# A retention, expert and feed-forward kernel: later slab loads, four row buffers, and unread TensorE products at the start and in the routing tail

## The chip, the core and the metric

The kernel runs on one core of one Trainium2 chip. The metric is the device time of one execution in microseconds; smaller is better. Before the change the median of three runs is 537.09 us (535.66 to 537.17).

## What is computed

Three stages follow each other, all in float32 (B=2, H=8 heads, S=768, head size D=64; N = 1536 tokens of width 512; E=8 experts).

```
state = gamma[h] * state + outer(k[t], v[t]);  y[t] = (q[t] @ state) / sqrt(D)      # per batch and head
x = y as N rows of 512
logits = x @ w_gate;  e = argmax(logits);  g = softmax(logits)[e]
slot = how many earlier tokens chose e;  kept if slot < capacity
x[i] = g * (relu(x[i] @ w1[e]) @ w2[e])   # 0 where the token was not kept
h = relu(x @ w_in);  out = (h * h) @ w_out
```

The recurrence is done in chunks of 128 tokens: masked scores inside a chunk, and a state carried from chunk to chunk.

## The kernel before

**Attention and routing loop.** Twelve tiles of 128 tokens (two batches of six chunks), t = 0 to 11. For a tile, PE makes the scores (`scores`, L981), products with the carried state (`from_state`, L989), products with the masked scores (`from_chunk`, L998) and the new state (`add_state`, L1008). The routing of the tile before is put between them: `route` (L1019 gate products, L1025 transposes to rows), `logits` (L1031), `rank_rows` (L1042, L1043) and `first_rows` (L1050). The last tile's routing stands behind the loop, then the count of the experts' tokens (L1075) and `transpose_slots` (L1084), which transposes the gathered rows of the first expert block. The order on each engine is the order in which the Python code writes it; engines meet at semaphores alone.

**Engines beside PE.** DVE masks scores (L719), makes xT (`keep_y`, L752), chooses experts and ranks tokens (L726 to L747), and after the loop computes the plan of expert blocks (L786 to L821). ACT scales q (`scale_q`, L511), copies the state (L520) and copies routing results out of PSUM (`copy_rows`: parts L526, rows L530). POOL scales v (`scale_v`, L427), writes slots by an indirect DMA (L436) and gathers rows for an expert block (L443). The first gather waits for all row stores.

**Loads.** SP's queue loads q, k, v tiles into three buffers each (`load_kq` L342, `load_kv` L347; 512 KB each, 256 KB for the last chunk of a batch) three tiles ahead: behind the scores of tile t it issues the first load of tile t+3, then `send_rows(t-1)` (L352), which stores 256 KB of finished rows, then the second load. Each of these waits in order on SP. The first four weight slabs (1 MB each) are loaded from ACT's queue (`load_slab`, L533) in tiles 2 to 5. ACT rounds slabs 0 and 1 to `w_hi` in halves in tiles 6 to 9 (L559), and DVE takes the rest into `w_lo` by quarters (`split_first`, L710): quarters 0 to 3 in tiles 7 to 10, quarters 4 to 7 behind the plan.

**Row buffers.** `x_rows` has two buffers. From tile 2 on, ACT waits for the store of two tiles ago before it copies the next rows.

**Expert blocks and the second layer.** Blocks of 232 slots loop over experts (L335, L337), then four groups of 512 tokens go through the second layer (L315). Both keep PE's products in a high and a low part.

Of the kernel before, what the change touches and what calls it, by code (L numbers as in the profile page):

```python
# [88 lines left out]
def build(nc, tiles_in, slabs, w_gate, consts, capacity, out, B, H, S, D, E):  # L89
# [22 lines left out]
    with ExitStack() as ctx:  # L112
        def sb(name, shape, dt):
            return ctx.enter_context(nc.sbuf_tensor(name, shape, dt))
# [73 lines left out]
        q_dec = [out_rows[:, i, :].rearrange("p (r t) -> p r t", r=NP) for i in range(2)]  # L188
        state = sb("state", [P, NP, P], F32)
        xT = sb("xT", [P, NP, P], F32)  # L190
        x_rows = sb("x_rows", [P, 2, DM], F32)


        parts = sb("parts", [P, P], F32)
# [64 lines left out]
        slot_ready = sem("slot_ready")  # L259
        picked_summed = sem("picked_summed")  # L260
        carrier = sem("carrier")
        row_sent = [sem(f"row_sent{i}") for i in range(2)]
        token_sent = sem("token_sent")
        count_ready = sem("count_ready")
        plan_ready = sem("plan_ready")
# [73 lines left out]
        @block.sync  # L339
        def _(sp):  # L340
            def load_kq(t):
                sp.dma_start(kq_in[t % 3], tiles_in[t * P:(t + 1) * P, 0:2 * BANK]).then_inc(kq_landed[t % 3], 16)  # L342

            def load_kv(t):

                a = BANK if chunk(t) == C - 1 else 0
                sp.dma_start(y_sorted[:, 4 * BANK * (t % 3) + 2 * BANK + a:4 * BANK * (t % 3 + 1)],  # L347
                             tiles_in[t * P:(t + 1) * P, 2 * BANK + a:4 * BANK]).then_inc(kv_landed[t % 3], 16)

            def send_rows(t):  # L350
                sp.wait_ge(rows_copied, t + 1)
                sp.dma_start(x_all[t * P:(t + 1) * P, :], x_rows[:, t % 2, :]).then_inc(row_sent[t % 2], 16)  # L352

            load_kq(0)
            sp.dma_start(cst[:, 0:first], consts[:, 0:first]).then_inc(causal_landed, 16)
            sp.dma_start(v_rows[0], tiles_in[0:P, 3 * BANK:4 * BANK]).then_inc(kv_landed[0], 16)
            sp.dma_start(k_rows[0], tiles_in[0:P, 2 * BANK:3 * BANK]).then_inc(first_k_landed, 16)
            load_kq(1)
            sp.dma_start(cst[:, first:], consts[:, first:]).then_inc(const_landed, 16)
            sp.dma_start(wg[:, :, :].rearrange("p k e -> p (k e)"), w_gate).then_inc(const_landed, 16)  # L360
            sp.dma_start(cap_i[:, :], capacity).then_inc(const_landed, 16)
            load_kv(1)
            load_kq(2)
            load_kv(2)
            sp.wait_ge(const_ready, 1)
            sp.dma_start(slot_token.rearrange("(p r) o -> p (r o)", p=P), zero_i[:, :]).then_inc(table_zero, 16)
            for t in range(NT):
                if t + 3 < NT:
                    sp.wait_ge(scores_ready, t + 1)
                    load_kq(t + 3)  # L370
                if t:
                    send_rows(t - 1)
                if t + 3 < NT:
                    if chunk(t) < C - 1:
                        sp.wait_ge(state_ready, to_state(t))
                    else:
                        sp.wait_ge(y_ready, t + 1)
                    load_kv(t + 3)
            send_rows(NT - 1)
            sp.wait_ge(token_sent, 16 * NT)  # L380
            sp.wait_ge(plan_ready, 1)
            nb = sp.value_load(n_blocks[0:1, 0:1], min_val=E, max_val=NPLAN - 1)
            last_i = sp.value_load(n_blocks[0:1, 1:2], min_val=E - 1, max_val=NPLAN - 2)
            with sp.Fori(0, last_i) as i:
                slab = sp.value_load(plan[0:1, PLAN_SLAB, ds(i + 1, 1)], min_val=0, max_val=MOE_SLABS)
                row = sp.value_load(plan[0:1, PLAN_ROW, ds(i + 1, 1)], min_val=0, max_val=(E - 1) * N + MORE * BLOCK)
                sp.wait_ge(xt_ready, 2 * i + 2)
                sp.sem_inc(carrier, 1)
                for r in range(2):
                    sp.dma_start(row_next[:, r:r + 1], slot_token[ds(row + r * P, P), :]).then_inc(row_next_landed, 16)  # L390
                for j in range(RING):
                    sp.wait_ge(split_done, RING * i + j + 1)
                    sp.dma_start(stage[:, j, :], slabs[ds((slab + j) * P, P), :]).then_inc(slab_landed[j], 16)

            for j in range(RING):
                at = (MOE_SLABS + j) * P
                sp.wait_ge(split_done, RING * last_i + j + 1)
                sp.dma_start(stage[:, j, :], slabs[at:at + P, :]).then_inc(slab_landed[j], 16)

            sp.wait_ge(record_sent, 16 * NT)  # L400
            sp.dma_start(rec_sorted[:, :, :], records.rearrange("(a p) c -> p a c", p=P)).then_inc(record_landed, 16)
            with sp.Fori(0, NG) as g:
                def load(n):
                    sp.wait_ge(split_done, nb * RING + g * 2 * RING + n + 1)
                    at = MOE_SLABS + (n + RING) % (2 * RING)
                    sp.dma_start(stage[:, n % RING, :], slabs[at * P:(at + 1) * P, :]
                                 ).then_inc(slab_landed[n % RING], 16)
                for n in range(RING):
                    load(n)
                with sp.If(g < NG - 1):  # L410
                    for n in range(RING, 2 * RING):
                        load(n)

        @block.gpsimd
        def _(pool):
# [39 lines left out]
                if t >= 2:  # L455
                    scatter(t - 2)
            scatter(NT - 2)
            for i in range(2):
                pool.wait_ge(row_sent[i], 16 * NT // 2)
            pool.wait_ge(row_first_ready, 1)  # L460
            gather()
            scatter(NT - 1)
# [37 lines left out]
        def _(act):  # L500
# [20 lines left out]
                                         ).then_inc(state_copied, 1)  # L521

            def copy_rows(t):
                i = t % 2
                act.wait_ge(parts_ready, t + 1)
                nc.scalar.activation(parts[:, :], ps_parts, ACT.Copy).then_inc(parts_copied, 1)  # L526
                if t >= 2:
                    act.wait_ge(row_sent[i], 16 * (t // 2))
                act.wait_ge(rows_ready, t + 1)
                nc.scalar.activation(x_rows[:, i, :], ps_rows, ACT.Copy).then_inc(rows_copied, 1)  # L530

# [14 lines left out]
            for t in range(NT):  # L546
                if chunk(t):
                    copy_state(t)
                if 2 <= t < 6:
                    load_slab(t - 2)  # L550
                if t:
                    copy_rows(t - 1)
                if t and t + 1 < NT and chunk(t + 1):
                    scale_q(t + 1)
                if 6 <= t < 10:

                    j, half = (t - 6) // 2, slice(t % 2 * SLAB // 2, (t % 2 + 1) * SLAB // 2)
                    act.wait_ge(slab_landed[j], 16)
                    nc.scalar.activation(w_hi[:, j, half], stage[:, j, half], ACT.Copy).then_inc(first_hi, 1)  # L559
            copy_rows(NT - 1)  # L560
# [129 lines left out]
        def _(dve):  # L690
# [64 lines left out]
            for t in range(NT):  # L755
                mask(t)
                if t == 0:
                    dve.wait_ge(const_landed, 48)
                    nc.vector.tensor_copy(cap_f[:, :], cap_i[:, :])
                    nc.vector.tensor_copy(token_i[:, :], const("token"))  # L760
                    nc.vector.tensor_copy(pair[:, :, :].rearrange("p t a -> p (t a)"), const("pair"))
                    nc.vector.tensor_scalar(picked[:, :], const("iota_e"), float(N // P), None, ALU.mult)
                if t:
                    choose(t - 1)
                if 7 <= t < 11:
                    split_first(t - 7)
                keep_y(t)
                if t:
                    rank_tile(t - 1)
                    hot_slots(t - 1)  # L770
# [195 lines left out]
        def _(pe):  # L966
# [79 lines left out]
            def first_rows(t):  # L1046
# [5 lines left out]
                                            skip_group_check=True)  # L1052
                return done

            for t in range(NT):
                scores(t)
                if t >= 2:
                    first_rows(t - 2)
                if t:
                    route(t - 1)  # L1060
                    logits(t - 1)
                if chunk(t):
                    from_state(t)
                from_chunk(t)
                if t:
                    rank_rows(t - 1)
                if chunk(t) < C - 1:
                    add_state(t)
            route(NT - 1)
            first_rows(NT - 2)  # L1070
            logits(NT - 1)
            rank_rows(NT - 1)
            first_rows(NT - 1).then_inc(first_ready, 1)
            pe.wait_ge(picked_summed, NT)
            nc.tensor.matmul(ps_count, ones[:, :], picked[:, :], start=True, stop=True).then_inc(count_ready, 1)  # L1075

            def transpose_slots(n):
# [3 lines left out]
                for r in range(2):  # L1081
# [2 lines left out]
                        done = nc.tensor.transpose(ps_xt[:, r, k, :], slot_rows[:, r, k * P:(k + 1) * P], ident)  # L1084
                    done.then_inc(xt_ready, 1)

            transpose_slots(1)
            pe.wait_ge(plan_ready, 1)
            nb = pe.value_load(n_blocks[0:1, 0:1], min_val=E, max_val=NPLAN - 1)
            last_i = pe.value_load(n_blocks[0:1, 1:2], min_val=E - 1, max_val=NPLAN - 2)  # L1090
# [142 lines left out]
```

## Time and profile before

| | |
|---|---|
| Median of three runs | 537.09 us |
| The profiled execution | 535.09 us |
| Its span | 533.3 us (1.8 us of the execution lie around it) |
| PE busy | 501.1 us, 94% |
| DVE, ACT, POOL busy | 284.6, 269.4, 135.9 us |
| Mean TensorE clock granted | 0.972 |
| HBM | 154 GB/s over the span |

The span is what the trace covers; all times "at" some microsecond count from its start. Busy time counts an engine's instructions; the chain of waits is followed back from the last instruction, at each step to what released it. The granted clock is 1.00 for TensorE's 2.4 GHz and 0.50 for 1.2 GHz.

### The profile page before, as it was taken

Reading aid. Unit: us, or ns where it says so; the run is one execution under the profiler, and the core shown is the slowest. Engines: PE = TensorE matmul, PEld = TensorE weight load, DVE = VectorE, ACT = ScalarE, POOL = GpSimd, SP = SyncE. Lnnn points to the kernel's source line nnn. Section 1 sums busy time; section 2 is a strip of 40 time slices with the busy share of each in tenths; the row PEclk is TensorE's granted clock in tenths of the full one; section 3 lists DMA queues with packets and bytes.
Section 4 is the critical chain, followed back from the end, with each engine's and each line's share of the span. In section 5 each row is a group of like instructions: output and inputs, shape, how many; then the busy total and the mean of one; then the engine's idle time right before and its main releaser. Section 6 shows DMA issues by size and latency. Waiting matters only on the chain.

```text
span 533.3 us, 8803 instructions
## 1 busy us (share of the span) xinstructions
PE 501.1 (94%) x3081; PEld 432.8 (81%) x3081; DVE 284.6 (53%) x519; ACT 269.4 (51%) x426; POOL 135.9 (25%) x123
## 2 busy tenths in 40 slices
PE   5987955999999999999999999999999999999993
PEld 5876844999999999999888888888888888888882
DVE  3664876788678777887753423426234334343111
ACT  3535664666677567676673334544434337343211
POOL 1314322210110100371051222253222235122212
PEclk9997985999999999999999999999999999999997
DMA  8999712674664765758623322226221232200002
GB/s 289 348 328 313 186 61 63 253 277 162 270 237 134 266 224 201 275 103 290 240 87 151 111 110 95 81 79 234 81 79 79 84 133 98 79 0 0 0 0 79
DMA packets 20708, 82.36 MB, mean 154 GB/s; under 512 B 6608, under 2 KB 6864, under 8 KB 13520
## 3 DMA queue, kind: packets, MB, share of 16 engines
q1 hardware_dynamic: 17104, 70.54, 38.5%
q0 software_dynamic: 3008, 7.36, 3.8%
q10 hardware_dynamic: 576, 4.19, 2.6%
q8 instruction: 12, 0.20, 0.2%
q14 instruction: 8, 0.07, 0.1%
HBM read 75.72 MB, written 6.36 MB: 154 GB/s over the span
## 4 chain that ended last, share of the span: by engine, by line
PE 88%; issue 5%; DVE 2%; DMA 1%; POOL 1%; ACT 1%; DVEq 0%; POOLq 0%; ACTq 0%
PE ps L315 48%; PE ps L335 20%; PE ps L337 10%; PE ps L998 2%; PE ps L981 2%; PE ps L1084 1%; PE ps L989 1%; PE ps L1008 1%; PE ps L1025 1%; DMA y_sorted<-tiles_in 1%; DMA slot_rows<-x_all,row_block 1%; ACT w_hi L536 1%; PE ps L1019 1%; POOL out L493 1%; POOL y_sorted L427 0%
## 5 line engine op out<-in xcount | busy, mean ns | idle before, releaser
L315 PE MATMUL ps<-w_hi,h_split 128*128 128x512 f32 x384 | 125.1, 389 | 0.0
L703 DVE TENSOR_TENSOR w_lo<-stage,w_hi 128x2048 fp32r<-128x2048 f32 x46 | 104.6, 2288 | 33.1 <-ACT w_hi L536 33.1
L315 PE MATMUL ps<-x_split,w_hi 128*128 128x512 f32 x384 | 118.3, 389 | 0.5 <-DVE x_split L924 0.5
L488 POOL TENSOR_TENSOR square<-relu 128x512 f32<-128x512 f32 x48 | 64.1, 1336 | 193.8 <-ACT relu L670 193.5
L536 ACT ACTIVATE w_hi<-stage 128x2048 fp32r<-128x2048 f32 x54 | 102.3, 1908 | 11.8 <-PE ps L315 11.8
L938 DVE TENSOR_TENSOR h_split<-square,h_split 128x512 fp32r<-128x512 f32 x48 | 33.2, 692 | 134.7 <-POOL square L488 134.7
L670 ACT ACTIVATE relu<-ps 128x512 f32<-128x512 f32 x48 | 28.6, 596 | 130.3 <-PE ps L315 130.3
L335 PE MATMUL ps<-x_split,w_hi 128*128 128x464 f32 x256 | 85.2, 386 | 1.3 <-DVE x_split L830 1.3
L315 PEld LDWEIGHTS ps<-x_split,w_hi 128*128 128x128 f32 x384 | 72.0, 188 | 15.7 <-DVE x_split L924 0.8
L315 PEld LDWEIGHTS ps<-w_hi,h_split 128*128 128x128 f32 x384 | 72.1, 188 | 15.1
L335 PE MATMUL ps<-h_split,w_hi 128*128 128x464 f32 x256 | 83.9, 380 | 0.3 <-DVE w_lo L703 0.3
L315 PE MATMUL ps<-x_split,w_lo 128*128 128x512 f32 x192 | 74.7, 389 | 0.0
L315 PE MATMUL ps<-w_lo,h_split 128*128 128x512 f32 x192 | 74.7, 389 | 0.0
L337 PE MATMUL ps<-x_split,w_lo 128*128 128x232 f32 x256 | 69.7, 272 | 0.0
L337 PE MATMUL ps<-h_split,w_lo 128*128 128x232 f32 x256 | 68.8, 269 | 0.0
L335 PEld LDWEIGHTS ps<-x_split,w_hi 128*128 128x128 f32 x256 | 49.2, 192 | 7.8 <-issue 1.7
L335 PEld LDWEIGHTS ps<-h_split,w_hi 128*128 128x128 f32 x256 | 48.0, 187 | 6.2 <-DVE w_lo L703 0.6
L337 PEld LDWEIGHTS ps<-x_split,w_lo 128*128 128x128 f32 x256 | 50.0, 195 | 0.0
L337 PEld LDWEIGHTS ps<-h_split,w_lo 128*128 128x128 f32 x256 | 48.8, 191 | 0.0
L315 PEld LDWEIGHTS ps<-x_split,w_lo 128*128 128x128 f32 x192 | 36.0, 188 | 7.5
L315 PEld LDWEIGHTS ps<-w_lo,h_split 128*128 128x128 f32 x192 | 36.0, 188 | 7.4
L869 DVE TENSOR_TENSOR relu<-ps,square 128x232 f32<-128x232 f32 x64 | 25.2, 395 | 23.0 <-ACT square L596 20.4
(126 smaller groups left out, 511.8 us busy)
## 6 DMA issues: line engine op xcount, KB each, us to landing
stage<-slabs SPq DMA_DIRECT2D x52, 1024.0 KB, 4.8
y_sorted<-tiles_in SPq DMA_DIRECT2D x21, 512.0 KB, 8.6
stage<-slabs ACTq DMA_DIRECT2D x4, 1024.0 KB, 11.1
x_all<-x_rows SPq DMA_DIRECT2D x12, 256.0 KB, 7.9
y_sorted<-tiles_in SPq DMA_DIRECT2D x4, 256.0 KB, 4.8
cst<-consts SPq DMA_DIRECT2D x1, 549.0 KB, 6.2
slot_rows<-x_all,row_block POOLq DMA_INDIRECT x16, 4.6
row_next<-slot_token SPq DMA_DIRECT2D x14, 0.5 KB, 2.4
```

Source lines behind the costliest of these rows:

```text
L315: done = nc.tensor.matmul(out_ap, w[a], x[b], start=first and n == 0, stop=last and n == 2)
L335: nc.tensor.matmul(bank[:, 0:2 * BLOCK].rearrange("p (c n) -> p c n", c=2), w[0], x, start=first, stop=False, skip_group_check=True)
L337: return nc.tensor.matmul(bank[:, 0:BLOCK], w[1], x[:, 0, :], start=False, stop=last, skip_group_check=True)
L488: nc.gpsimd.tensor_tensor(square[:, f % 2, :], relu[:, f % 2, :], relu[:, f % 2, :], ALU.mult).then_inc(f_square, 1)
L493: nc.gpsimd.indirect_dma_start(out=out, out_offset=bass.IndirectOffsetOnAxis(ap=rec_group[:, t, 0:1], axis=0), in_=out_rows[:, t, :], in_o ...
L536: return nc.scalar.activation(w_hi[:, j, :], stage[:, j, :], ACT.Copy)
L670: nc.scalar.activation(relu[:, f % 2, :], ps[:, f % UP, :], ACT.Relu).then_inc(f_relu, 1)
L703: nc.vector.tensor_tensor(w_lo[:, j, :], stage[:, j, :], w_hi[:, j, :].bitcast(F32), ALU.subtract).then_inc(split_done, 1)
L869: nc.vector.tensor_tensor(hidden[:, f % 4, :], ps[:, f % UP, 0:BLOCK], part[:, f % 4, :], ALU.add).then_inc(h_summed, 1)
L938: nc.vector.tensor_tensor(h_lo[:, f % 4, :], square[:, f % 2, :], h_hi[:, f % 4, :].bitcast(F32), ALU.subtract).then_inc(f_h_ready, 1)
L981: done = nc.tensor.matmul(ps_scores[:, hp, r, :], kT_in[t % 3][lo:hi, r, :], q[lo:hi, r, :], start=True, stop=True)
L998: done = nc.tensor.matmul(ps_y[lo:hi, r, :], v_dec[t % 2][:, r * P + lo:r * P + hi], attn[:, hp, r, :], start=chunk(t) == 0 and r == 0, st ...
```

## The change

- `x_rows` gets four buffers and four semaphores in place of two; ACT waits from tile 4 on, for the store of four tiles ago.
- ACT issues the loads of slabs 0 to 3 in tiles 5, 7, 9 and 10 (were 2, 3, 4, 5).
- ACT's four half-slab copies to `w_hi` stand in tiles 7, 8, 10 and 11 (were 6 to 9). DVE's quarters 0 to 3 stand in tiles 8 to 11 (were 7 to 10).
- Ahead of the loop PE makes 32 products of 128x128 bf16 ones, in a bank that nobody has written yet and nobody reads before it is begun anew.
- Behind the loop PE makes products of `w_hi` with itself (128x128 by 128x512) into the first bank, which nobody reads: 3 before the last `route`, 5 after the last `logits`, 2 after the last `rank_rows`, 24 before the first `transpose_slots`, 2 after it. The first of them waits for `split_done` to be 1, which DVE's quarter 3 gives.

```diff
-        x_rows = sb("x_rows", [P, 2, DM], F32)
+        x_rows = sb("x_rows", [P, 4, DM], F32)
...
-        row_sent = [sem(f"row_sent{i}") for i in range(2)]
+        row_sent = [sem(f"row_sent{i}") for i in range(4)]
...
-                sp.dma_start(x_all[t * P:(t + 1) * P, :], x_rows[:, t % 2, :]).then_inc(row_sent[t % 2], 16)
+                sp.dma_start(x_all[t * P:(t + 1) * P, :], x_rows[:, t % 4, :]).then_inc(row_sent[t % 4], 16)
...
-            for i in range(2):
-                pool.wait_ge(row_sent[i], 16 * NT // 2)
+            for i in range(4):
+                pool.wait_ge(row_sent[i], 16 * NT // 4)
...
-                i = t % 2
+                i = t % 4
...
-                if t >= 2:
-                    act.wait_ge(row_sent[i], 16 * (t // 2))
+                if t >= 4:
+                    act.wait_ge(row_sent[i], 16 * (t // 4))
...
-                if 2 <= t < 6:
-                    load_slab(t - 2)
+                if t in (5, 7, 9, 10):
+                    load_slab((5, 7, 9, 10).index(t))
...
-                if 6 <= t < 10:
-
-                    j, half = (t - 6) // 2, slice(t % 2 * SLAB // 2, (t % 2 + 1) * SLAB // 2)
+                if t in (7, 8, 10, 11):
+
+                    n = (7, 8, 10, 11).index(t)
+                    j, half = n // 2, slice(n % 2 * SLAB // 2, (n % 2 + 1) * SLAB // 2)
...
-                if 7 <= t < 11:
-                    split_first(t - 7)
+                if t >= 8:
+                    split_first(t - 8)
...
+            pe.wait_ge(ones_ready, 1)
+            for _ in range(32):
+                nc.tensor.matmul(ps[:, 4, 0:P], ones[:, :], ones[:, :], start=True, stop=True)
             for t in range(NT):
                 scores(t)
...
+            def spin(n):
+
+                for _ in range(n):
+                    nc.tensor.matmul(ps[:, 0, :], w_hi[:, 0, 0:P], w_hi[:, 0, 0:BANK], start=True, stop=True)
+
+            pe.wait_ge(split_done, 1)
+            spin(3)
             route(NT - 1)
             first_rows(NT - 2)
             logits(NT - 1)
+            spin(5)
             rank_rows(NT - 1)
+            spin(2)
             first_rows(NT - 1).then_inc(first_ready, 1)
...
+            spin(24)
             transpose_slots(1)
+            spin(2)
             pe.wait_ge(plan_ready, 1)
```

## Rows read from the trace of the kernel before

**Rows 1.** The page: busy time, share of the span and instructions.

```profile
PE 501.1 (94%) x3081; PEld 432.8 (81%) x3081; DVE 284.6 (53%) x519; ACT 269.4 (51%) x426; POOL 135.9 (25%) x123
```

**Rows 2.** The chain that ended last, in order: start us, us, what.

```profile
14.21 1.02 PE ps L998 x16
15.37 0.61 PE ps L1008 x16
15.98 1.09 PE ps L981 x16
...
45.68 1.05 PE ps L1008 x16
46.73 2.01 PE ps L981 x16
...
262.78 257.33 PE ps L315 x1134
```

**Rows 3.** Timeline of PE, 24 to 50 us: start, us, line, idle before.

```profile
26.19 1.16 PE L981 MATMUL ps<-out_rows,y_sorted 64*128 64x128 f32 x16
33.14 1.16 PE L981 MATMUL ps<-out_rows,y_sorted 64*128 64x128 f32 x16 [1.18 <-ACT out_rows L511]
...
43.56 1.97 PE L998 MATMUL ps<-relu,y_sorted 128*64 128x128 f32 x16 [3.30 <-POOL y_sorted L427]
```

**Rows 4.** Waits, 0 to 80 us: total us, times, longest us.

```profile
POOL y_sorted L427 <- DMA y_sorted<-tiles_in: 44.1, 12, 7.1
...
ACT x_rows L530 <- DMA x_all<-x_rows: 11.7, 4, 4.5
```

**Rows 5.** Stretches: PE, PEld, DVE, ACT, POOL busy, then PEclk, DMA share, GB/s.

```profile
2.00:42.00 40.00, 32.92 (x432) 27.96 (x432) 21.76 (x89) 14.85 (x44) 9.38 (x9) 1.00 1.01 340
...
40.30:42.00 1.70, 0.00 (x0) 0.00 (x0) 0.86 (x6) 0.00 (x0) 0.00 (x0) 1.00 1.01 395
42.50:43.50 1.00, 0.00 (x0) 0.00 (x0) 0.00 (x0) 0.00 (x0) 1.00 (x1) 0.50 1.04 186
43.50:48.50 5.00, 4.94 (x50) 4.42 (x50) 1.67 (x6) 3.35 (x8) 3.11 (x4) 0.50 1.02 392
...
76.50:84.00 7.50, 0.24 (x3) 0.16 (x3) 6.64 (x29) 5.91 (x4) 2.47 (x3) 0.50 0.18 50
...
88.30:93.00 4.70, 4.64 (x15) 4.25 (x16) 2.80 (x16) 2.15 (x3) 0.12 (x1) 0.50 0.21 39
```

**Rows 6.** Slab issues on the page; landing times of the tile loads.

```profile
stage<-slabs ACTq DMA_DIRECT2D x4, 1024.0 KB, 11.1
...
DMA to landing us min/median/max: 4.0/8.6/16.3
```

**Rows 7.** Timelines of PE and DVE, the first 14 us.

```profile
4.73 2.08 PE L981 MATMUL ps<-y_sorted 64*128 64x128 f32 x16 [4.73 <-DMA y_sorted<-tiles_in]
...
12.00 0.43 PE L1019 MATMUL ps<-xT,wg 128*32 128x128 f32 x8
...
1.83 0.17 DVE L694 MEMSET ones<- 128x128 bf16 x1
...
10.38 0.15 DVE L759 CAST cap_f<-cap_i 128x1 f32<-128x1 int32 x1 [2.16 <-DMA cap_i<-capacity]
```

**Rows 8.** Timelines of PE and POOL, 68 to 90 us, the routing tail.

```profile
73.51 0.42 PE L1019 MATMUL ps<-xT,wg 128*32 128x128 f32 x8 [0.75 <-DVE xT L752]
...
75.94 0.17 PE L1042 MATMUL ps<-pick,before 128*128 128x8 bf16 x1 [1.16 <-DVE pick L733]
...
84.28 1.11 PE L1084 MATMUL ps<-cst,slot_rows 128*128 128x128 f32 x4 [7.19 <-DMA slot_rows<-x_all,row_block]
85.92 1.12 PE L1084 MATMUL ps<-cst,slot_rows 128*128 128x128 f32 x4 [0.52 <-DMA slot_rows<-x_all,row_block]
88.36 0.75 PE L335 MATMUL ps<-x_split,w_hi 128*128 128x464 f32 x1 [1.32 <-DVE x_split L830]
...
80.92 0.97 POOL L443 DMA_INDIRECT slot_rows<-x_all,row_block  x1 [5.56 <-DMA x_all<-x_rows]
```

## The prediction

> **What bounds the kernel now.** I read the page first: PE is busy for 94% of the span [rows 1], so time can only come from stretches in which PE idles or runs slowly. The chain of waits says where these are. From 262.78 us to the end it is one piece of 257.33 us of matmuls without a gap [rows 2], and the change touches nothing there. All that can move lies ahead of 88.36 us, where the first expert block starts. The timeline of PE shows three places.
>
> First, the attention loop. A tile costs PE about 5.1 us when nothing is late (starts at 15.98 and 26.19, two tiles apart) [rows 2, 3]. Tile 5 starts 6.95 us after tile 4, held by ACT's scaled q, and ahead of 43.56 us PE idles for 3.30 us for POOL's scaled v of tile 6 [rows 3]. The waits name the causes: POOL waits 44.1 us in all for loads of tiles, and ACT 11.7 us for the row stores, since it has only two row buffers [rows 4]. The DMA engines are full from 2 to 42 us, at 340 GB/s [rows 5], and the four slabs of 1 MB [rows 6] are loaded in that stretch.
>
> Second, TensorE's clock. It is at 1.00 (2.4 GHz) from 40.3 to 42 us, where PE is idle, and at 0.50 (1.2 GHz) for 43.5 to 48.5 us, where PE works densely [rows 5]. The same mixed pieces take 1.97, 1.05 and 2.01 us there, against 1.02, 0.61 and 1.09 us at full clock [rows 2, 3]. It is at 0.50 again from 76.5 us, in the sparse routing tail, and still from 88.3 to 93 us, when the first expert block has started [rows 5]. The first scores also take 2.08 us [rows 7], the low-clock duration, though the counter reads 1.00 there: the durations decide.
>
> Third, the routing tail: PE waits for short DVE and ACT steps, then for the gather of the first block's rows, which lands at 84.28 and 85.92 us [rows 8].
>
> **The change, part by part.** *Slabs later, four row buffers.* Each slab is issued from ACT's queue at tiles 5, 7, 9, 10 in place of 2 to 5. Work per tile on the DMA engines without slabs: two loads of 512 KB and a store of 256 KB, 1.31 MB in 5.1 us, 257 GB/s, against the 340 GB/s that they moved [rows 5]. So before tile 5 they keep up, and what disappears is: tile 5's delay, 6.95 - 5.1 = 1.8 us; the wait of 3.30 us; and, as PE then doesn't idle, the low clock behind it, (1.97 + 1.05 + 2.01) - (1.02 + 0.61 + 1.09) = 2.3 us [rows 2, 3]. Sum 7.4 us. Four row buffers take ACT's wait for stores away; it also held SP's queue, since SP waits for the copied rows ahead of its next load. If slabs alone moved, that cover would probably do too, so I give the buffers no term of their own.
>
> What is late next: in tiles 5 to 8 the DMA engines must move 4 x 1.31 + 2.1 = 7.3 MB in 20.5 us, 358 GB/s, over 340. The excess is 0.4 MB, 1.1 us of delay at 340 GB/s. A tile's load is issued two tiles, about 10 us, before its user needs it, and landed in 4.0 us at best, 8.6 us in the median of the congested kernel [rows 6], so I cost this at nothing; with the cover gone it would cost up to the old wait (rival B). Slabs 2 and 3 come when the last tile loads are issued and have over 25 us until the first block. ACT's copies of the first two slabs are the same four of half a slab, now at tiles 7, 8, 10, 11; DVE's quarters move one tile on, to 8 to 11. Both stand ahead of waits for PE in the tile loop, as they do now; the last DVE quarter stands ahead of the last tile's xT, in its wait for PE. Cost nothing.
>
> *Products ahead of the scores.* 32 bf16 products of 128 columns, from when the ones are written (1.83 + 0.17 = 2.0 us) [rows 7]. No row has this form. A 512-column product takes 257.33 us / 1152 = 0.223 us at full clock [rows 2], so I take 128 columns at half clock as 0.223 / 4 x 2 = 0.11 us, 3.6 us in all: scores go from 4.73 to about 5.6 us. If the weight loads did not overlap, they would add as much again, and scores would start near 9 us. In return the clock is up sooner: now the mix is at full speed only at tile 1's end. How much this can bring is capped by DVE: it waits for the last constants until 10.38 us and has about 1 us of work from there to the end of xT, so the first routing products come not before 11.4 us, against 12.00 us now [rows 7]. Most 0.6 us; I take 0.5 us, with -2.5 us as the other end, from the loads that don't overlap.
>
> *Products in the tail.* They read w_hi of slab 0, so they add a wait for its last DVE quarter, done before the last tile's xT. At 0.223 us each: 3 take 0.67 us, in a gap of 0.75 us ahead of 73.51; 5 take 1.12 us, in 1.16 us ahead of 75.94; 24 take 5.4 us in 7.19 us; the last 2 take 0.45 us in 1.32 us [rows 8]. The first two groups fit with under 0.1 us to spare, and routing, logits and rank stand behind them on PE: I charge 0.1 us, at most 0.4 us. The gather itself is issued at 80.92 us behind the last row store, which PE's filling can't hasten [rows 8].
>
> What the tail's products bring is the clock. Until about 82.4 us PE is now dense, so the fall ahead of 76.5 us doesn't come there. But then PE is idle until 84.28 us, 1.9 us, and up to 88.36 us it has only 1.1 + 1.1 us of transposes and 0.45 us of products. In the loop the clock fell after 1.7 to 2.2 us of idling from 40.3 us on, between 42 and 42.5 us [rows 5]. So I expect it to fall once more in this gap. It then rises again some 5 us after dense work starts (43.5 to 48.5 us low, 88.3 to 93 us low) [rows 5], and dense work now starts with the transposes near 85.9 us, not at 88.36. That leaves it low until about 91 us in place of just over 93: 2.3 us of low clock, worth half, 1.1 us. Ends: 0 (nothing gained), and half of 4.9 us plus 0.4 us from the second transposes, which take 1.12 us at low clock [rows 8], 2.9 us (it never falls). I take 1.1 us, nearest to the rows on how it fell and rose. The Trainium skill, *TensorE: Matmul & The Clock Gate*, section "Why this matters for your kernels", asks to keep idle gaps between bursts of matmuls short, or the clock drops; by that rule the filling may hold it, and the tail would bring 2.9 us (rival C).
>
> **Sum**: 7.4 + 0.5 - 0.1 + 1.1 = 8.9 us off the profiled execution's 535.1 us, 526.2 us. That execution was 2.0 us under the median of the runs, 537.1 us; against that median I predict 528.2 us.
>
> **Rivals.** *B: the loads are late again*, at tiles 7 or 8, since 358 GB/s are asked where 340 were moved. For it: the loop's DMA is full even now, and landings took up to 16.3 us [rows 6]. Against it: the excess, 1.1 us, is small beside the lead of 10 us. If one wait with a fall of the clock comes back whole, 3.3 + 2.3 = 5.6 us: 533.8 us. The Trainium skill, *DMA: Bandwidth & Descriptors*, section "Queues, rings and completion order", has each DMA engine take turns between queues with work; by it a slab on ACT's queue takes half of the engines from the tiles while it lasts. *C: the clock holds* through the gap, 1.8 us better than the forecast: 526.4 us. For it: the idle runs are cut to under 2 us; against it: the fall at 42 us. *D, slower:* ACT waits in order, at tile 7, for slab 0, issued at tile 5. All of ACT's later copies, and so PE, wait behind it. It has about 12 us; each us beyond costs one. To end slower than before, it needs over 12 + 8.9 = 21 us. Four slabs took 11.1 us in the median, tile loads 16.3 us at worst [rows 6]; at 22 us, 538.2 us or more. *E: nothing changes*, because the loop is bound by PE elsewhere and the clock loses in the tail what it gains: 537 us. The gap of 3.30 us speaks against it.
>
> **How the numbers follow.** Forecast 0.65, B 0.12, C 0.18, D 0.03, E 0.02. The range of 525.0 to 531.5 us holds the forecast with C and most of the bounds (warm-up at -2.5 us gives 531.2), and leaves out B, D and E, 0.17. A measurement of this kernel tells 0.3% (1.6 us) from no change: faster 0.65 + 0.12 + 0.18 = 0.95, same 0.02, slower 0.03.
>
> **What would show it.** Right: tile starts 5.1 us apart from tile 1 to 11, no wait of POOL's v on PE's side, no ACT wait for stores, PEclk at 1.00 through the loop, attention's end near 64.9 us in place of 72.8 (73.51 less the gap of 0.75); the first expert matmul near 80.4 us; a shorter low stretch of PEclk behind it; the 257 us of the second layer as before. Wrong: PE idle for POOL or ACT at tiles 5 to 9 (B), no low stretch at all (C), ACT waiting for stage (D), gaps between the last attention product and the gather longer than now (the filling delays), or first scores past 6 us.

## The result and the profile after

The changed kernel takes 532.9 us in the median of 20 runs against 536.5 us for the one before on the same chip: ratio 0.994, 95% interval 0.992 to 0.996. That is 3.6 us, where 8.9 us were forecast, and outside the forecast range. On two other chips, in the experiments below, the same kernel gave 1.001 (0.999 to 1.003) and 0.999 (0.997 to 1.001): most of the gain does not hold from chip to chip. The profiled execution took 533.0 us, 2.1 us less than the one before, with a span of 531.2 us.

The timeline of PE, start, duration and idle time before, for the scores (L982), the new products (L1059), and the first routing products (L1020), which answer to [rows 3, 7]:

```profile
2.05 3.59 PE L1059 MATMUL ps<-ones 128*128 128x128 bf16 x32 [2.05 <-DVE ones L695]
5.58 1.21 PE L982 MATMUL ps<-y_sorted 64*128 64x128 f32 x16
...
10.15 1.16 PE L982 MATMUL ps<-out_rows,y_sorted 64*128 64x128 f32 x16 [0.77 <-ACT out_rows L511]
11.73 0.43 PE L1020 MATMUL ps<-xT,wg 128*32 128x128 f32 x8 [0.41 <-DVE xT L753]
...
31.04 1.16 PE L982 MATMUL ps<-out_rows,y_sorted 64*128 64x128 f32 x16
35.56 1.16 PE L982 MATMUL ps<-y_sorted 64*128 64x128 f32 x16
40.06 1.16 PE L982 MATMUL ps<-out_rows,y_sorted 64*128 64x128 f32 x16
...
50.51 1.16 PE L982 MATMUL ps<-out_rows,y_sorted 64*128 64x128 f32 x16
56.59 1.16 PE L982 MATMUL ps<-out_rows,y_sorted 64*128 64x128 f32 x16 [0.88 <-ACT out_rows L511]
63.27 1.16 PE L982 MATMUL ps<-out_rows,y_sorted 64*128 64x128 f32 x16 [1.47 <-ACT out_rows L511]
```

The old waits at tiles 5 and 6 are gone: tiles 5, 6 and 7 start at 31.04, 35.56 and 40.06 us. But tiles 10 and 11 are late (PE waits 0.88 and 1.47 us), held by ACT's scaled q. PE's last attention product, before and after:

```profile
71.53 1.09 PE L998 MATMUL ps<-relu,y_sorted 128*64 128x128 f32 x16
...
66.63 1.09 PE L999 MATMUL ps<-relu,y_sorted 128*64 128x128 f32 x16
```

It ends at 67.7 us; it was 72.6 us. So the loop gave 4.9 us, not 7.9.

The waits, 0 to 80 us, show that it is loads again [rows 4], while ACT's wait for row stores is gone:

```profile
POOL y_sorted L427 <- DMA y_sorted<-tiles_in: 43.7, 12, 5.6
...
ACT out_rows L511 <- DMA y_sorted<-tiles_in: 11.1, 4, 6.5
...
POOL slot_rows L443 <- DMA x_all<-x_rows: 8.3, 1, 8.3
```

The last of them is the second surprise. The chain of the tail, in order:

```profile
69.72 0.61 ACT x_rows L530
70.34 7.49 DMA x_all<-x_rows
77.98 0.75 issue
78.73 0.28 POOL slot_rows L443
...
80.00 3.57 DMA slot_rows<-x_all,row_block
83.61 1.13 PE ps L1098 x4
...
86.05 0.75 PE ps L335
```

The last row store, issued at 70.34 us, lands 7.5 us later. Before, by the timeline of SP and the view of the rows' tile, it was issued at 75.24 us and landed in 4.9:

```profile
75.24 0.32 SPq L352 DMA_DIRECT2D x_all<-x_rows  x1
...
DMA to landing us min/median/max: 4.9/4.9/4.9
```

The first gather waits for it. From the end of attention to the first block it is now 86.05 - 67.73 = 18.3 us, and was 88.36 - 72.62 = 15.7 us: 2.6 us lost. The steps between did not change. The last routing products start 0.88 us behind attention (0.89 before), the count 4.29 us (4.30 before).

The clock of the changed kernel, in stretches (columns as in [rows 5]):

```profile
78.00:80.50 2.50, 0.00 (x0) 0.00 (x0) 1.45 (x3) 0.00 (x0) 1.47 (x2) 1.00 0.05 11
81.00:86.00 5.00, 3.08 (x10) 1.96 (x10) 1.38 (x3) 1.11 (x2) 1.00 (x1) 0.50 0.26 85
86.00:91.00 5.00, 4.95 (x17) 4.51 (x17) 2.79 (x16) 2.45 (x3) 0.19 (x1) 0.50 0.31 105
91.50:93.50 2.00, 2.00 (x14) 1.83 (x13) 1.84 (x4) 1.14 (x4) 1.70 (x2) 1.00 0.98 397
```

The timeline of PE's filling and of the transposes behind it:

```profile
72.04 5.73 PE L1077 MATMUL ps<-w_hi 128*128 128x512 f32 x24
82.09 1.11 PE L1098 MATMUL ps<-cst,slot_rows 128*128 128x128 f32 x4 [4.32 <-DMA slot_rows<-x_all,row_block]
```

The 24 products hold the clock at 1.00 through the routing tail, PE then idles for 4.32 us, and the clock is at 0.50 (1.2 GHz) from 81 to 91 us. The first block loses as much to it as before: its first 5 us are at the low clock in both. Sum of this pair of profiles: 4.9 - 2.6 = 2.3 us, less 0.2 us from the first block to the second layer (174.66 us against 174.42), is the 2.1 us by which the spans differ.

### The profile page after: what moved, and what is told of

The parts are those of the page before. It is cut to its first block, busy times and chain, and to the rows that moved or that the text cites. A ratio compares the mean times of both kernels' runs of the same rounds, so it can differ in the third digit from the quotient of the medians.

```text
span 531.2 us, 8938 instructions
## 1 busy us (share of the span) xinstructions
PE 509.1 (96%) x3149; PEld 438.5 (83%) x3149; DVE 284.0 (53%) x519; ACT 269.5 (51%) x426; POOL 134.3 (25%) x123
## 4 chain that ended last, share of the span: by engine, by line
PE 87%; DMA 6%; DVE 2%; issue 2%; ACT 1%; POOL 1%; SPq 1%; POOLq 0%; DVEq 0%; ACTq 0%
PE ps L315 48%; PE ps L335 20%; PE ps L337 10%; DMA y_sorted<-tiles_in 3%; PE ps L999 2%; DMA x_all<-x_rows 1%; PE ps L1098 1%; PE ps L990 1%; PE ps L982 1%; DMA cap_i<-capacity 1%; PE ps L1026 1%; DMA slot_rows<-x_all,row_block 1%; ACT w_hi L536 1%; PE ps L1020 1%; PE ps L1009 1%
## 5 line engine op out<-in xcount | busy, mean ns | idle before, releaser
L315 PEld LDWEIGHTS ps<-x_split,w_hi 128*128 128x128 f32 x384 | 72.0, 188 | 15.7 <-DVE x_split L925 0.8
L337 PE MATMUL ps<-x_split,w_lo 128*128 128x232 f32 x256 | 69.9, 273 | 0.0
```

What stands on the lines that cost most here:

```text
L315: done = nc.tensor.matmul(out_ap, w[a], x[b], start=first and n == 0, stop=last and n == 2)
L337: return nc.tensor.matmul(bank[:, 0:BLOCK], w[1], x[:, 0, :], start=False, stop=last, skip_group_check=True)
```

## The experiments

Every ratio is to the kernel before, on the same chip, with its 95% interval. Runs e1 to e4 shared a chip, e5 to e8, e9 to e12, and e13 to e16. "Attention" is where the last attention product ends, "to block" the time from there to the first expert matmul, "store" the time from issue to landing of the last row store, "block to layer" from the first expert matmul to the second layer; all us, from each run's one profile.

| | ratio | attention | to block | store | block to layer |
|---|---|---|---|---|---|
| before | | 72.6 | 15.7 | 4.9 | 174.4 |
| changed | 0.994 (0.992 to 0.996) | 67.7 | 18.3 | 7.5 | 174.7 |
| e1 no products | 1.002 (0.998 to 1.005) | 71.4 | 19.8 | 9.0 | 174.7 |
| e2 products only | 0.997 (0.994 to 1.000) | 77.2 | 16.3 | 5.3 | 173.9 |
| e3 slabs 2, 3 in tile 11 | 0.994 (0.992 to 0.997) | 68.5 | 20.9 | 10.1 | 173.9 |
| e4 two row buffers | 0.998 (0.995 to 1.002) | 72.0 | 15.9 | 5.7 | 172.9 |
| e5 three scatters behind | 1.010 (1.006 to 1.014) | 71.3 | 12.9 | 2.2 | 182.9 |
| e6 no scatters of tiles 0 to 9 | 0.978 (0.972 to 0.985) | 68.1 | 14.2 | 3.9 | 172.9 |
| e7 slabs 2, 3 behind the gather | 0.990 (0.987 to 0.994) | 69.0 | 15.2 | 4.9 | 174.0 |
| e8 40 products for 24 | 0.998 (0.995 to 1.001) | 69.8 | 19.3 | 8.8 | 173.0 |
| e9 changed, again | 1.001 (0.999 to 1.003) | 75.4 | 15.5 | 4.6 | 174.8 |
| e10 e7, one scatter behind | 0.993 (0.990 to 0.996) | 69.9 | 13.8 | 3.1 | 178.3 |
| e11 e10, slab 1 in tile 11 | 0.994 (0.991 to 0.997) | 67.0 | 16.7 | 6.0 | 176.6 |
| e12 before, no scatters 0 to 9 | 0.981 (0.977 to 0.984) | 68.3 | 13.4 | 2.0 | 174.6 |
| e13 changed, third | 0.999 (0.997 to 1.001) | 74.2 | 17.6 | 6.5 | 173.1 |
| e14 e7 again | 0.990 (0.986 to 0.994) | 68.5 | 15.3 | 5.1 | 174.2 |
| e15 slabs 1 to 3 late | 0.993 (0.990 to 0.995) | 65.9 | 20.0 | 9.0 | 174.3 |
| e16 no tail products | 0.999 (0.996 to 1.001) | 75.8 | 16.5 | 5.5 | 175.0 |

**Halves of the change.** e1 takes all products out; e2 is the kernel before with all of them.

```diff
-            for _ in range(32):
-                nc.tensor.matmul(ps[:, 4, 0:P], ones[:, :], ones[:, :], start=True, stop=True)
...
-            spin(3)
...
-            spin(24)
```

> The changed kernel without any unread product: slabs later and four row buffers alone. Before it stands at 536.5 us, with the whole change at 532.9 us. Theory 1 (the loop's loads are where the gain stops: slabs 1 to 3 still share the DMA engines with the tile loads for tiles 10 and 11): the loop still ends some 4.5 to 5 us earlier than before, with PE's waits of about 0.9 and 1.5 us ahead of tiles 10 and 11, and the time is 532 to 534 us. Theory 2 (the products in the tail made the last row store land late, 7.5 us after its issue against 4.9 us before, and so took back 2.6 us): here it lands within 5 us, and the time is at or under 531 us. If the slow landing is chance, it can come here as well.

> Before with the unread products added, at the start and in the tail, slabs and row buffers as before. Theory 1: the loop keeps its waits at tiles 5 and 6 (1.8 and 3.3 us, and the low clock behind them) and the products bring at most 0.3 us at the start and 1 us in the tail: 535 to 536.5 us. Theory 2: the last store lands some 2.6 us later than without the products, and the kernel is slower than before, 537 to 539 us.

e1: later slabs with four buffers bring nothing that can be measured, where I had forecast 7.4 us for them. In its profile the loop ends only 1.2 us earlier than before, and the last store gives more than that back: it landed in 9.0 us without any product. So theory 2 falls: PE's filling doesn't delay it. e2: 0.3% faster, with an interval that reaches 1.000, and not slower; its store landed in 5.3 us with all the products ahead of it. Its one profile ends attention late, at 77.2 us, a reminder that one execution stands for little in this loop.

**Slabs in tile 11, and two row buffers.**

```diff
-                if t in (5, 7, 9, 10):
-                    load_slab((5, 7, 9, 10).index(t))
+                if t in (5, 7):
+                    load_slab((t - 5) // 2)
+                if t == 11:
+                    load_slab(2)
+                    load_slab(3)
```

> The whole change with slabs 2 and 3 issued in tile 11 in place of 9 and 10. Theory 1: PE's waits ahead of tiles 10 and 11 (2.4 us in sum) go or shrink to under 0.5 us, the last attention product ends near 65.5 us in place of 67.7, and the time falls by some 2 us to 530.5 to 531.5 us. Rival: slab 1, issued in tile 7, already made the queue late; then at least half of the waits stay and the time stays above 532 us.

> The whole change, but with two row buffers as before. Theory 1: stores land 7 to 8 us after their issue, up to 16 us, and a buffer of two is wanted again after about 10 us; so while slabs 0 to 3 are in flight ACT waits again for stores and the loop ends 1 to 3 us later than with four: 534 to 536 us. Rival (the buffers bring nothing once the slabs are later): within 0.5 us of the changed kernel, 532.4 to 533.4 us.

e3: tiles 10 and 11 are on time (5.14 us apart), tiles 8 and 9 are late instead (they start 6.35 and 6.87 us behind the tile before), and slab 3, in flight until 80.8 us, meets the last store, which takes 10.1 us. The forecast gain came half and went in the tail. e4 lies between the changed kernel's three ratios; the buffers' part cannot be told from nothing. With two of them ACT does wait for stores again, as its waits of 0 to 80 us show, but the time doesn't follow:

```profile
ACT x_rows L530 <- DMA x_all<-x_rows: 10.9, 5, 4.7
```

**The scatters.** e5 moves the 4-byte slot scatters of tiles 8 to 10 behind the first gather:

```diff
-                if t >= 2:
+                if 2 <= t < NT - 2:
                     scatter(t - 2)
-            scatter(NT - 2)
...
             gather()
-            scatter(NT - 1)
+            for t in range(NT - 4, NT):
+                scatter(t)
```

> The whole change, with POOL's slot scatters of tiles 8, 9 and 10 behind the first gather in place of ahead of it. Theory (bunched scatters hold the last row store's landing: in the changed kernel the scatters at 66.4, 67.8 and 69.5 us are acknowledged one after the other until 76.9 us, and the store issued at 70.3 us lands at 77.8 us): the store now lands within 5 us of its issue, the first block starts some 2.5 us earlier relative to the end of attention (15.7 us in place of 18.3), and the time is 0.985 to 0.992 of before. Rival (the landing is late because DMA engines fetch instructions at that time, 1.8 and 2.2 us each): the landing stays at 7 us or more and the ratio at 0.994.

> The whole change, leaving out the slot scatters of tiles 0 to 9 (later expert blocks then gather other rows; the work is the same in size). Theory (the 4-byte scatters stall the engines' writes, and that is what keeps the DMA engines near 330 GB/s and makes loads for tiles 8 to 11 late): packets of the row stores stay near 84 ns, PE's waits at tiles 8 to 11 vanish, and attention ends 2 us or more earlier, near 65 us. Rival (row stores and loads alone are too much with the slabs): the waits stay within 0.5 us of the changed kernel's 2.7 us.

The chain of e5:

```profile
73.93 2.23 DMA x_all<-x_rows
...
84.15 8.13 DMA slot_token<-token_i,slot_i
...
95.92 1.99 DMA row_next<-slot_token
...
102.31 7.56 DMA slot_rows<-x_all,row_block
109.92 1.12 PE ps L1098 x4
```

The store lands in 2.2 us, and the first block follows 12.9 us behind attention. The scatters held it; the rival, instruction fetches, had it land in 7 us or more. The kernel is slower all the same, where a gain was forecast. The four scatters are landed only at 92.3 us, the second block's rows only at 109.9, and PE waits for them: 182.9 us from block to layer, 8 us more. e6 leaves the scatters of tiles 0 to 9 out, with every load and store in place. Its tiles 7 to 11 start 5.1 us apart, as the timeline of PE shows:

```profile
43.06 1.16 PE L980 MATMUL ps<-out_rows,y_sorted 64*128 64x128 f32 x16
...
48.20 1.16 PE L980 MATMUL ps<-out_rows,y_sorted 64*128 64x128 f32 x16
...
58.47 1.16 PE L980 MATMUL ps<-out_rows,y_sorted 64*128 64x128 f32 x16
```

That is 20.6 us from tile 7 to tile 11, where the changed kernel took 23.2. Yet its attention ends at 68.1 us, not near 65 as expected: up to tile 7 this run was 3.0 us later than the changed kernel, with the clock at 0.50 from about 11.5 to 15 us, before the changed kernel's first scatter at 19 us. Its row stores land sooner. The landing times of e6's stores, from the view of the rows' tile:

```profile
DMA to landing us min/median/max: 2.0/5.1/7.0
```

and of the changed kernel's:

```profile
DMA to landing us min/median/max: 5.5/7.6/16.4
```

The tile loads on SP's queue too, first e6's, then the changed kernel's:

```profile
DMA to landing us min/median/max: 3.5/6.3/9.5
...
DMA to landing us min/median/max: 3.9/8.1/15.3
```

So from tile 7 on the bytes alone did fit, as forecast; it is the scatters beside them that make loads and stores late. A scatter also takes 1.0 us of POOL's own time, but that isn't what held the tiles: in the changed kernel POOL stood waiting for a load ahead of each of its 12 scalings of v (43.7 us in all). e12 says the same of the kernel before. In both, SP waits for the two scatters that are left in place of twelve.

```diff
-                if t >= 2:
-                    scatter(t - 2)
             scatter(NT - 2)
```

> The kernel before, leaving out the slot scatters of tiles 0 to 9 (later expert blocks then gather other rows; the work is the same in size). Theory (the scatters' small writes, not the slabs, made tiles 5 and 6 late in the kernel before): PE's waits of 1.8 and 3.3 us shrink to under half, though the slabs are loaded in tiles 2 to 5, and the ratio is 0.980 to 0.986. Rival (slabs in tiles 2 to 5 are too much by themselves): the waits stay within 1 us of before and only the tail is shorter, ratio 0.990 or more.

```profile
42.46 1.16 PE L979 MATMUL ps<-out_rows,y_sorted 64*128 64x128 f32 x16 [1.40 <-ACT out_rows L509]
```

With slabs still in tiles 2 to 5, tile 5 is on time and one wait of 1.40 us stands ahead of tile 7, in place of 1.8 + 3.3 us and a fall of the clock; ratio 0.981. A kernel can't leave the scatters out, but their price, some 2%, is larger than all that the change moves. Not all of the 2% is the loop's: in these two profiles the second layer, which the scatters don't touch, is 0.7 to 0.8 us shorter as well, and no run tells why.

**More filling.**

> The whole change, with 40 products in place of 24 ahead of the first transposes, 3.6 us more. In the changed kernel PE ended them at 77.8 us, idled 4.3 us until the gathered rows, the clock fell at 80.8 us and stayed low for 5.1 us of the first block. Theory (the filling is too short for the landing that this kernel has): the clock stays at 1.00 into the first block, which saves half of 5.1 us, 2.5 us, plus 0.4 us in the transposes: ratio 0.988 to 0.991. Where the rows land sooner the products delay them by up to 1.5 us. Rival (a fall doesn't hang on the length of the gap): as the changed kernel, 0.994.

The edit is `spin(40)` for `spin(24)`. PE's timeline in the tail:

```profile
74.09 9.34 PE L1077 MATMUL ps<-w_hi 128*128 128x512 f32 x40
85.47 0.66 PE L1098 MATMUL ps<-cst,slot_rows 128*128 128x128 f32 x4 [2.04 <-DMA slot_rows<-x_all,row_block]
87.02 0.71 PE L1098 MATMUL ps<-cst,slot_rows 128*128 128x128 f32 x4 [0.90 <-DMA slot_rows<-x_all,row_block]
89.05 0.75 PE L335 MATMUL ps<-x_split,w_hi 128*128 128x464 f32 x1 [0.46 <-DVE x_split L831]
```

The gap shrank to 2.04 us and the transposes ran at the full clock (0.66 us). Still the clock fell, at 87.5 us for 3.4 us: the block's first product takes 0.75 us, as at low clock before [rows 8]. The ratio shows no gain. The length of the gap ahead of the transposes doesn't decide by itself: with gaps of 1.52 (e9), 1.80 (e7), 2.04 (e8) and 2.10 us (e2) the clock fell within about 3 us of the block's start, with 1.99 (e14) and 2.46 us (e4) it stayed at 1.00 to the block and through it.

**Fewer slabs in the loop.** e7 (and e14, the same kernel) issues slabs 2 and 3 when the gather is over:

```diff
-                if t in (5, 7, 9, 10):
-                    load_slab((5, 7, 9, 10).index(t))
+                if t in (5, 7):
+                    load_slab((t - 5) // 2)
...
             split_x(1)
+            load_slab(2)
+            load_slab(3)
```

> The whole change, with slabs 2 and 3 issued by ACT behind the first block's split of x, when the loop and the first gather are over. Theory (slabs 2 and 3 hold up the last tile loads in the changed kernel, and held up the last store when they were issued in tile 11): no wait ahead of tiles 10 and 11, the last store lands in 5 to 7 us, the first block starts 1.5 to 2.5 us earlier, and the time is 0.988 to 0.992 of before. Rival (slabs 0 and 1 alone are enough to make tiles 8 and 9 late, as they did when 2 and 3 went to tile 11): the waits only move, and the ratio stays at 0.993 to 0.995. A third: the slabs come too late for the first block, whose copies of them start at 89 us, and it loses 1 to 3 us there.

> The changed kernel with slabs 2 and 3 behind the first block's split of x, scatters where they were, a second time. Theory (fewer bytes in the loop leave the loads room for the scatters' stalls): 0.3 to 0.6% faster than the changed kernel on this chip, first block to second layer within 174.5 us. Rival: the 0.990 that it gave before was its chip, and it equals the changed kernel here.

0.990 on two chips, and 0.9% under the changed kernel beside it on the second (0.990 against 0.999, intervals apart). It beats both kernels. The third theory falls: the first block is not short of slabs (174.0 and 174.2 us). Waits do move to tiles 8 to 10 (e14: starts at 45.96, 51.80, 58.89 us), 2.7 us in sum.

> The changed kernel itself, once more, beside the others on one chip: a second sample of its profile. If the account so far holds: ratio 0.992 to 0.996; the last store lands more than 6 us after its issue because the scatters of tiles 8 to 10 crowd ahead of it; PE waits 2 to 3 us in sum somewhere in tiles 7 to 11. If the late store was chance, it lands in 5 us here.

> The changed kernel a third time, as the base for the three beside it. It gave 0.994 of before on one chip and 1.001 on another. Theory (its gain hangs on when the scatters' writes fall among the tile loads and the last store, which differs between chips and executions): a ratio between 0.992 and 1.002, PE waits of 2 to 7 us in sum in tiles 7 to 11, and from the end of attention to the first block 15.5 to 18.5 us.

These show what the slabs do at their worst. The timeline of PE in e13:

```profile
57.55 1.16 PE L982 MATMUL ps<-out_rows,y_sorted 64*128 64x128 f32 x16
...
66.84 1.54 PE L982 MATMUL ps<-out_rows,y_sorted 64*128 64x128 f32 x16 [3.04 <-ACT out_rows L511]
```

and its chain in the same stretch:

```profile
48.48 17.01 DMA y_sorted<-tiles_in
```

Tile 11's q was issued at 48.48 us and took 17 us, through slabs 1, 2 and 3, and the clock fell at 67.5 us on top. Attention ends at 74.2 us, later than in the kernel before. In e9 the same load, issued at 46.78 us, took 19.4 us. In e3 and e14, without slabs 2 and 3 on its way, it took 12.2 and 13.2 us. e9 missed what was expected of it: its ratio is 1.001, not up to 0.996, and its last store landed in 4.6 us, not in over 6, as if the late store were chance. The times of the scatters tell more (below, "The last store"). In seven profiles of this slab schedule with four buffers (changed, e1, e5, e8, e9, e13, e16) it ends between 67.7 and 75.8 us, mean 72.2; in three with slabs 2 and 3 behind the gather (e7, e10, e14) between 68.5 and 69.9.

> The changed kernel with slabs 2 and 3 issued behind the first block's split of x, and only the scatter of tile 10 moved behind the first gather (three moved ones made the second block 8 us late). Theory: the last store lands 1 to 3 us sooner than with slabs 2 and 3 moved alone (4.9 us there), the second block is not late (first block to second layer within 174.5 us), and the ratio is 0.985 to 0.989. Rival: the scatters of tiles 8 and 9 still hold the store, and the ratio stays at 0.990; or two scatters behind the gather are already too many, and first block to second layer takes 176 us or more, ratio 0.993 or worse.

> As the kernel with slabs 2 and 3 late and one scatter moved, and slab 1 issued in tile 11 in place of 7, with ACT's two halves of it behind its clearing of y. Theory (slab 1 in tiles 7 to 9 makes the loads for tiles 8 and 9 late, 1.65 and 1.63 us of waits): these waits fall to under 1 us in sum, attention ends some 2 us earlier, and the ratio is 0.981 to 0.986. Rival: the loop's loads are late from the scatters and stores alone, the waits stay at 2 us or more, and the ratio doesn't move.

> The same with slab 1 issued in tile 11 as well, and its two halves behind ACT's clearing of y; scatters where they were. With the scatter of tile 10 moved behind the gather this kernel had waits of only 1.2 us in tiles 7 to 9, but its second block was 2.5 us late. Theory: both gains stay and the loss goes: attention ends near 67 us, first block to second layer within 174.5 us, and it is the fastest of the four, 0.6 to 0.9% under the changed kernel. Rival: the last store lands 2 to 3 us later without the moved scatter and it is no faster than the one with slabs 2 and 3 late.

e10 moves only `scatter(NT - 2)` behind the gather. The store lands in 3.1 us, and yet the second block is late by 4 us: not even one more scatter has room there. e11 and e15 issue slab 1 in tile 11 and round it behind the clearing:

```diff
-                if t in (7, 8, 10, 11):
+                if t in (7, 8):
...
+            act.wait_ge(slab_landed[1], 16)
+            for n in range(2):
+                half = slice(n * SLAB // 2, (n + 1) * SLAB // 2)
+                nc.scalar.activation(w_hi[:, 1, half], stage[:, 1, half], ACT.Copy).then_inc(first_hi, 1)
```

Attention does end earliest, at 67.0 and 65.9 us, but e15's last store, with the slab in flight until 70.5 us and the scatters ahead of it, lands in 9.0 us: the loop's gain is given back in the tail, as its rival had it.

**The tail's products alone.** e16 is the changed kernel without its five groups of products in the tail; the 32 ahead of the scores stay.

> The changed kernel without the 36 products in the tail, the 32 ahead of the scores kept. Theory (as forecast: they save about 1.1 us of low clock in the first block, and nothing else): 0.2% slower than the changed kernel on this chip, the clock at 0.50 from some 4 us behind attention's end. Rival (the gap until the rows land is long enough for the clock to fall anyway, so they save nothing): the same within 0.1%.

538.65 against 538.42 us: no difference that the interval of 0.23% can tell. The profiles hint at one. From the first block to the second layer the kernels with the products and all four slabs early take 174.7, 173.9, 173.9, 172.9, 173.0, 174.8 and 173.1 us (changed, e2, e3, e4, e8, e9, e13; mean 173.7), those without (before, e1, e16) 174.4, 174.7 and 175.0 (mean 174.7). The clock goes the same way: without the products it is at 0.50 for the first 5 to 6 us of the block in all three, with them for 0 to 6 us (e4 and e13 not at all, e9 the longest). But the two groups overlap.

## Why the prediction was wrong, step by step

- **Slabs later, 7.4 us.** The old waits and the low clock behind them did go. The step that failed is "What is late next", where I costed the load delays at nothing. I set 10 us of lead against a median landing of 8.6 us from [rows 6]; under both queues tile 11's q took 15.3 us in the changed kernel, 17.0 in e13 and 19.4 in e9. (The lead was in truth longer: a landing of 15.3 us cost PE a wait of 1.47 us, so it had about 14.) And I counted slabs 2 and 3 as harmless because "the last tile loads are issued" by then: issued they are, but not landed. e14 takes these two slabs away and gains 0.9% over the changed kernel beside it. e1 has the term's real size: its interval allows a gain of 0.2% at most, where 7.4 us are 1.4%. Other waits came in their place: in e1 PE waits 1.91 us in tile 8 for POOL's scaled v, and the clock falls behind that, at 52 us.
- **What lay beneath.** I treated the DMA engines as a rate, 340 GB/s, and never looked at the scatters, which the change doesn't touch. e6 and e12 show that they make the loads late with the old schedule and with the new. Rival B named the place, not this cause.
- **The last store.** "The gather itself is issued at 80.92 us behind the last row store, which PE's filling can't hasten": true, but I took its landing for fixed. It took 7.5 us in place of 4.9 us. e5 shows that the scatters ahead of it hold it; a late loop pushes them together (POOL issues them at 66.44, 67.75 and 69.51 us in the changed kernel, at 67.42, 69.53 and 74.41 before), since the scatter of tile 8 stands behind the scaling of tile 11's v, which waits for its load. It differs from run to run, 4.6 to 7.5 us in the changed kernel's three profiles, and not by chance alone. In all eleven profiles with these three scatters ahead of the store and no slab in flight (before, changed, e1, e2, e4, e7, e8, e9, e13, e14, e16) the store is issued 3.6 to 9.1 us behind the scatter of tile 8 and lands 11.4 to 14.3 us behind it: in the main, the closer it follows (3.6 us in e1 and e8), the longer it takes (9.0 and 8.8 us); in e9 it followed after 9.1 us and took 4.6.
- **Products ahead of the scores, 0.5 us.** The 32 products took 3.59 us, as worked out (3.6), and the scores started at 5.58 us (5.6). First routing products came 0.27 us earlier, not 0.5: scores of tile 1 waited 0.77 us for scaled q, and xT for the constants.
- **Products in the tail.** Their own cost was 0, charged 0.1. The clock fell in the gap and rose 5 us after dense work began, as forecast, but the gap was 4.3 us, for the late store, not the 1.9 us of the forecast; after gaps near 2 us it fell in some runs and held in others. The gain, forecast 1.1 us, is 0 in the paired profiles and 1.0 us in the mean of the profiles above. The timed comparison can't show it. The Trainium skill's advice, *TensorE: Matmul & The Clock Gate*, section "Why this matters for your kernels", stood for rival C; the traces bear it out in part: in e8 a gap of 2.04 us did not save the clock, while in e4, with one of 2.46 us, it stayed at 1.00.

What stays open: why a run of the changed kernel lands at 67.7 or at 75 us. Instruction fetches hold single DMA engines for 1 to 4 us near the last store. In the changed kernel the two of them take 1.8 and 2.2 us and are recorded before 69.2 us, and none is recorded from 70 to 79 us, so they don't account for a landing at 77.8; a smaller part in other runs can't be told from the scatters'. What let the clock fall after some short gaps and not after others is open too.

## What to carry to other kernels

A load moved behind others still stands in front of their landing: compare its time with when they land, under the load that the move makes, not with when they are issued. When DMA looks merely full, ask what kind of packets fill it, and take each kind away once; here the smallest ones cost most. In a loop this close to its loads, one pair of profiles says little; repeat the kernel on a second chip before a gain of half a per cent is believed.

## What the runs showed that I had not expected

Small scatters hold unrelated stores. The issues of the changed kernel, 70 to 79 us, us to landing last:

```profile
x_all<-x_rows SPq DMA_DIRECT2D x1, 256.0 KB, 7.5
slot_token<-token_i,slot_i POOLq DMA_INDIRECT x1, 7.4
slot_rows<-x_all,row_block POOLq DMA_INDIRECT x1, 3.3
```

The scatter issued at 69.51 us, 512 bytes on another queue, takes 7.4 us and lands at 76.9, the store of 256 KB lands just behind, at 77.8. With all three moved, the last store lands in 2.2 us (e5); with only that of tile 10 left, in 2.0 us (e12) and 3.9 us (e6).

It isn't the moving of the bytes that takes so long. In e1 the store is issued at 74.06 us and lands at 83.08. What the DMA engines moved from 74 to 84 us, in 40 slices of 0.25 us:

```profile
GB/s 0 0 0 67 361 393 230 0 66 0 0 0 0 0 0 0 0 0 0 0 0 0 0 0 0 0 0 0 0 0 0 0 0 0 0 0 0 0 0 0
```

All its packets are recorded by 76.5 us, and its count comes 6.6 us later. The 66 behind them is an instruction fetch of 4.3 us; even if it starts only there, the count comes more than 2 us after its end. The Trainium skill, *DMA: Bandwidth & Descriptors*, section "Queues, rings and completion order", has a transfer's completion count written only after every earlier write of that DMA engine, of whatever queue; the traces agree with it: e1's store, behind three scatters, had its count 6.6 us after its last packet, and e5's, with none of them ahead, landed in 2.2 us in all.
